# Attention before two mixture layers: the order of ScalarE's evictions, and which engines prepare the first pair of heads

## What was changed

For the first pair VectorE copies the Q rows and ScalarE the K rows as soon as both have landed, instead of GpSimd; K^T of that pair goes through the bank BANK_X, so that its transposes wait for no eviction. The identity is made by VectorE from a running count, its transpose and a comparison; GpSimd's affine_select is gone and a tensor_scalar on one column of ones stands in its place. ScalarE runs a tanh on one column at the beginning. In each step where c is 1, ScalarE evicts the finished x ahead of its tanh, where before the tanh (and, where there is one, the splitting of a weight piece) came first.

```diff
+        count_words, first_scalar = take(160), take(1)
...
+        def turn_bank(p, m):
+            return BANK_X if is_step(p, 0) and m == 1 else BANK_TR
...
         def _(pool):
-            pool.memset(ident, 0.0).then_inc(s_id, 1)
             pool.memset(ones_f, 1.0).then_inc(s_one, 1)
...
-            pool.wait_ge(s_id, 1)
-            pool.affine_select(out=ident, in_=ident, compare_op=ALU.not_equal, fill=1.0, base=0,
-                               pattern=[[-1, 128]], channel_multiplier=1).then_inc(s_id, 1)
+            pool.wait_ge(s_one, 1)
+            pool.tensor_scalar(first_scalar, ones_f[:, 0:1], 1.0, 1.0, ALU.mult, ALU.mult)
...
-                if c < 2 and pair_live(P + 2):
+                if c < 2 and pair_live(P + 2) and not is_step(P + 2, 0):
...
         def _(act):
-            act.wait_ge(s_con, 3)
+            act.wait_ge(s_one, 1)
+            act.activation(abs_out[:, 0:1], ones_f[:, 0:1], ACT.Tanh)
+            act.wait_ge(s_qkl[0], 32)
+            act.activation(qk_rows[1][0:TP], loaded[0][0:TP, 1].rearrange("p (h c d) -> p c h d", h=2, c=NC), ACT.Copy).then_inc(s_rows, 1)
...
+                if c == 1 and pair_live(P - 2):
+                    wait(act, s_PV, NC * (P - 1))
+                    out = xT_pair[...]
+                    act.activation(out, psum[:, BANK_X, 0:S].rearrange("p (u t) -> p u t", u=2), ACT.Copy).then_inc(s_X, 1)
                 if chunk_live(g + 3):
                     slot, n = (i + 3) % 4, blocks(i + 3)
                     wait(act, s_S, g + 4)
                     wait(act, s_PT, g)
+                    if is_step(g + 3, 0):
+                        act.wait_ge(s_con, 3)
                     act.activation(prob[slot][:, 0:n], psum[:, BANK_S:BANK_S + n, 0:S], ACT.Tanh, scale=rcap_t).then_inc(s_T, 1)
                 if splits_at(it, i, part):
                     win_hi(split_piece_of(it, i))
-                if c == 1 and pair_live(P - 2):
-                    ...
...
         def _(dve):
+            column, row = count_words[:, 0:128], count_words[:, 128:160]
+            dve.wait_ge(s_one, 1)
+            dve.tensor_tensor_scan(column, ones_f, ones_f, 0.0, ALU.add, ALU.max).then_inc(s_id, 1)
+            dve.wait_ge(s_id, 1)
+            dve.transpose(row, column[:, 0:32]).then_inc(s_id, 1)
+            dve.wait_ge(s_id, 2)
+            for a in range(4):
+                part = slice(32 * a, 32 * a + 32)
+                dve.tensor_scalar(ident[part], column[part], row[part, 0:1], 32.0 * a, ALU.subtract, ALU.is_equal).then_inc(s_id, 1)
+            dve.wait_ge(s_qkl[0], 32)
+            dve.tensor_copy(qk_rows[0][0:TP], loaded[0][0:TP, 0].rearrange("p (h c d) -> p c h d", h=2, c=NC)).then_inc(s_rows, 1)
...
-                    dve.tensor_copy(kT[(i // NC + 1) % 2], psum[:, BANK_TR, 0:S]).then_inc(s_kT, 1)
+                    dve.tensor_copy(kT[(i // NC + 1) % 2], psum[:, turn_bank(P + 1, 1), 0:S]).then_inc(s_kT, 1)
...
                 def turn_qk(m):
-                    wait(pe, s_rows, 2 * (P + 2) + m + 1)
-                    if m == 0:
+                    if is_step(P + 2, 0):
+                        pe.wait_ge(s_rows, 2)
+                    else:
+                        wait(pe, s_rows, 2 * (P + 2) + m + 1)
+                    if is_step(P + 2, 0):
+                        pass
+                    elif m == 0:
                         wait(pe, s_kT, P + 2)
                     else:
                         wait(pe, s_qT, P + 3)
```

More of the change, by code:

```diff
@@ L636, in step @@
                 g, P, c = 2 * NC * it + i, 2 * it + i // NC, i % NC
+                if c == 1 and pair_live(P - 2):
+                    wait(act, s_PV, NC * (P - 1))
+                    out = xT_pair[:, bass.ds((P - 2) // 6, 1), :, bass.ds((P - 2) % 6, 1), :].rearrange("p b u k t -> p (b u) (k t)")
+                    act.activation(out, psum[:, BANK_X, 0:S].rearrange("p (u t) -> p u t", u=2), ACT.Copy).then_inc(s_X, 1)
                 if chunk_live(g + 3):
@@ L643, in step @@
                     win_hi(split_piece_of(it, i))
-                if c == 1 and pair_live(P - 2):
-                    wait(act, s_PV, NC * (P - 1))
-                    out = xT_pair[:, bass.ds((P - 2) // 6, 1), :, bass.ds((P - 2) % 6, 1), :].rearrange("p b u k t -> p (b u) (k t)")
-                    act.activation(out, psum[:, BANK_X, 0:S].rearrange("p (u t) -> p u t", u=2), ACT.Copy).then_inc(s_X, 1)
                 if chunk_live(g + 2):
@@ L1368, in _ @@
             pe.wait_ge(s_one, 1)
-            pe.wait_ge(s_id, 2)
+            pe.wait_ge(s_id, 6)
             def step(it, i, part):
@@ L1417, in turn_qk @@
                     for cc in range(NC):
-                        last = pe.transpose(psum[:, BANK_TR, cc * TP:(cc + 1) * TP], qk_rows[m][0:TP, cc].rearrange("p h d -> p (h d)"),
+                        last = pe.transpose(psum[:, turn_bank(P + 2, m), cc * TP:(cc + 1) * TP], qk_rows[m][0:TP, cc].rearrange("p h d -> p (h d)"),
                                             ident[0:TP, 0:TP])
```

## The computation

```python
# q, k, v: (4, 12, 448, 64)
scores = scale * np.matmul(q, k.transpose(0, 1, 3, 2))
scores = cap * np.tanh(scores / cap)
scores = scores - np.max(scores, axis=-1, keepdims=True)
attn = np.exp(scores)
attn = attn / (np.sum(attn, axis=-1, keepdims=True) + 1e-09)
x = np.matmul(attn, v)                      # then to (1792, 768)
...
h = np.maximum(x @ w_in, 0.0)               # w_in (768, 2048)
y = (h * h) @ w_out                         # w_out (2048, 768)
...
# then every token goes to one of 8 experts with two matmuls each
```

## Baseline

| what | value |
|---|---|
| median of the runs | 1107.17 us |
| the profiled execution's own time | 1108.04 us |
| its span in the trace | 1106.3 us |
| TensorE busy | 1042.9 us (94%) |
| VectorE busy | 828.0 us (75%) |
| ScalarE busy | 599.2 us (54%) |
| GpSimd busy | 201.2 us (18%) |
| P*V matmuls (line 1398) | 93.1 us busy, 18.9 us idle before them |

### One profiled run, no edit

How to read it: one execution, slowest core, us unless ns; L and a number is a source line. 1 busy time by engine, 2 the same in 40 slices (tenths; PEclk the granted TensorE clock), 3 DMA queues, 4 the chain that set the end, 5 groups by cost and what they waited for, 6 DMA issues and landing times.

```text
span 1106.3 us, 24810 instructions
## 1 busy us (share of the span) xinstructions
PE 1042.9 (94%) x9468; PEld 846.1 (76%) x9468; DVE 828.0 (75%) x1678; ACT 599.2 (54%) x948; POOL 201.2 (18%) x322
## 2 busy tenths in 40 slices
PE   4999999899989999999999999999995999999996
PEld 1444444444449899999999999999994988888885
DVE  2989998999995965666586665566667899999971
ACT  3877777888865433323362111111326688777881
POOL 1534443444340000000000000000002132122201
PEclk9999999999999999999999999999996999999999
DMA  3561111212006000000150000002265566777401
GB/s 78 164 182 50 50 58 43 59 50 66 18 17 229 1 3 1 2 1 1 31 200 24 4 27 27 26 27 100 67 229 168 181 259 256 274 276 266 164 14 50
DMA packets 56996, 103.53 MB, mean 94 GB/s; under 512 B 6224, under 2 KB 34640, under 8 KB 56912
## 3 DMA queue, kind: packets, MB, share of 16 engines
q1 hardware_dynamic: 54352, 91.33, 24.4%
q0 software_dynamic: 2560, 11.01, 3.3%
HBM read 91.32 MB, written 11.01 MB: 93 GB/s over the span
## 4 chain that ended last, share of the span: by engine, by line
PE 83%; DVE 6%; issue 4%; ACT 4%; DMA 1%; POOL 1%; ACTq 1%; SPq 0%; DVEq 0%; POOLq 0%
PE psum L1516 20%; PE psum L1449 20%; PE psum L1650 10%; PE psum L1636 9%; PE psum L1387 6%; PE psum L1398 6%; PE psum L1407 4%; PE psum L1565 2%; DVE arena L950 2%; PE psum L1418 1%; ACT arena L652 1%; PE psum L1536 1%; PE psum L1618 1%; PE psum L1460 1%; ACT arena L647 1%
## 5 line engine op out<-in xcount | busy, mean ns | idle before, releaser
L1516 PE MATMUL psum<-arena 128*128 128x224 f16 x2304 | 232.3, 259 | 0.0
L1449 PE MATMUL psum<-arena 128*128 128x224 f16 x2304 | 223.7, 259 | 0.0
L1449 PEld LDWEIGHTS psum<-arena 128*128 128x128 f16 x2304 | 220.0, 98 | 2.9 <-issue 1.5
L1516 PEld LDWEIGHTS psum<-arena 128*128 128x128 f16 x2304 | 215.8, 98 | 1.0 <-issue 0.2
L525 POOL TENSOR_SCALAR arena<-arena 128x448 f32<-128x448 f32 x168 | 107.8, 652 | 178.8 <-DVE arena L932 178.7
L1650 PE MATMUL psum<-arena 128*112 128x384 f16 x768 | 127.1, 326 | 0.4 <-issue 0.4
L652 ACT ACTIVATE arena<-arena 128x448 f32<-128x448 f32 x168 | 125.7, 750 | 0.3 <-DVE arena L952 0.3
L1407 PEld LDWEIGHTS psum<-arena 128*112 128x112 f32 x672 | 71.7, 135 | 67.4 <-issue 53.3
L641 ACT ACTIVATE arena<-psum,arena 128x896 f32<-128x896 f32 x96 | 87.8, 914 | 63.9 <-PE psum L1387 63.6
L1650 PEld LDWEIGHTS psum<-arena 128*112 128x112 f16 x768 | 99.3, 130 | 24.8 <-issue 0.8
L1636 PE MATMUL psum<-arena 128*128 128x224 f16 x1152 | 114.5, 262 | 3.5 <-DVE arena L1300 2.0
(11 more groups left out here) (222 smaller groups left out, 1304.9 us busy)
## 6 DMA issues: line engine op xcount, KB each, us to landing
arena<-moe_w SPq DMA_DIRECT2D x16, 3072.0 KB, 12.4
arena<-moe_w_out SPq DMA_DIRECT2D x32, 384.0 KB, 3.8
arena<-moe_w_in SPq DMA_DIRECT2D x16, 384.0 KB, 5.4
arena<-q SPq DMA_DIRECT2D x24, 224.0 KB, 2.9
arena<-k SPq DMA_DIRECT2D x24, 224.0 KB, 3.1
arena<-v SPq DMA_DIRECT2D x24, 224.0 KB, 2.6
y_rows<-arena SPq DMA_DIRECT2D x16, 336.0 KB, 3.2
arena<-y_rows,arena POOLq DMA_INDIRECT x16, 4.5
```

What stands on the lines that cost most here:

```text
L1449: last = pe.matmul(out, w_split[:, f, z, k * 128:(k + 1) * 128], x[u % 2][:, k, :], start=(k == 0 and m == 0), stop=(k == KD - 1 and m == 2))
L1516: last = pe.matmul(out, w_split[:, k, z, m * 128:(m + 1) * 128], g[u][:, k, :], start=(k == 0 and j == 0 and (0 < u < NU - 1 or m % 2 == 0 ...
```

## Timing with the edit

Run time went down by 1.5%.

The change made the kernel faster by 1.5%: the median fell from 1107.22 to 1090.43 us (four runs each, 1106.67 to 1107.72 and 1089.84 to 1090.95). The ratio is 0.9847, 95% interval 0.9836 to 0.9859.

A forecast was written before the change was run, and what follows sets the result against it. TensorE was taken to bound the attention, VectorE the stage with the measuring. 1107.2 less 5 (start) and 9 (order: 2, 6 and 1) gave 1093.2, stated as 1094 us; 8 times in 10 between 1089.5 and 1100.

The forecast's parts named there:

- the start: Before the first scores: without GpSimd, table load and shared bank in the chain, scores at about 11.3 us, 5 us earlier.
- the stage with the splitting: Pairs where VectorE splits the weights: of TensorE's 8.3 us wait for the eviction of x, 6 us gained.
- the stage with the measuring: Pairs where VectorE also measures the weights: VectorE becomes the bound, so of some 5 us only 2 us gained.
- "issue" of 2.70 us: At the start: 2.70 us passing between the landing of K's first rows at 7.84 us and GpSimd's affine_select.
- The early pairs: First attention pairs: x evicted ahead of the tanh gives 1 us.
- The rival: All 24 pairs: delayed tanh and row maximum cost 0.3 us each, start lost to slow TensorE; about 1110 us, slower 0.03.

## Looking back

### Why the prediction was right in direction and too small

The measured 16.8 us have two causes. The larger is the order: TensorE no longer idles in front of P*V (the product of the probabilities with V) until ScalarE has evicted x, 18.9 us of idle time before and 0.7 after. With the eviction of x ahead of the tanh, alone, the kernel took 1097.2 us, 10.1 less than before. The other is the start: the first scores no longer wait for GpSimd and ran at 7.80 us instead of 16.42. With the new start alone the kernel took 1099.7 us, 7.6 less.

The forecast was 1094 us, between 1089.5 and 1100; 1090.4 is inside, close to the lower end, and partly by luck. Two terms of the sum were too small by 2.6 us each (the start by medians, the stage with the splitting by the traces), and one was too large by 2.5 (the stage with the measuring). Had that one given the 2 us counted for it, the kernel would have taken about 1088 us, an estimate (1090.4 less 2.5) that lies below the range.

**The start: forecast 5 us, measured 7.6 by medians, 8.6 between the two traces.** The mechanism was right: GpSimd's copies, the table load and the shared bank stood in a row before the first scores, and the change took all three out. The forecast had the first scores at about 11.3 us; they ran at 7.80, and 3.4 of these 3.5 us are one number. Mis-sized was the arrival of the data, and by a misreading: the prediction took the "DMA arena<-k" that the chain of waits shows, landing at 7.84 us, for the first pair's K. Its issue at 2.75 us gives it away, for that is the fourth load of rows, the second pair's K; the first pair's K was issued at 1.29 us and landed 3.2 us later. The rows lay ready from 4.5 us on. What held everything was GpSimd, which made the copies and the identity; its first operation behind its memsets began at 10.58 us in the trace before and between 8.97 and 10.92 us in the other six traces (the changed kernel and five variants), whether it was affine_select or a tensor_scalar on one column. With the copies given back to GpSimd and the rest of the change left in, the first scores ran at 14.08 us instead of 7.80 and the kernel took 1095.2 us. The table load and the shared bank together were 1.7 us of the start. For the "issue" of 2.70 us the prediction looked only at what lay behind the wrong landing; GpSimd's idle time, 8.49 us, was the number to use.

The Trainium skill, in "GPSIMD Engine Reference", section 2.1 "Instruction dispatch", says that the first call to a freshly loaded kernel of GpSimd pays some 6 us that no instruction in the profile shows. The trace agrees in kind, with 7.0 to 9.0 us of unexplained idle time in the seven traces of this case, but no run here shows what GpSimd does in it, and the page speaks of kernels loaded at run time. The same skill, in "ScalarE: Activation LUTs", section "What ACT_TABLE_LOAD costs", gives about 1283 ns for the load and 1380 ns of drain beside it. The load took 1.28 us here too; a drain isn't seen, the early tanh began at 2.10 us, 0.01 us after the load's end.

**The early pairs: forecast 1 us, measured 1.3** for the two pairs ahead of the measuring, 12.40 us each before and 11.77 after. A pair's length here and below is the time from ScalarE's eviction of its predecessor's Q^T to that of its own; pairs count from 0.

**The stage with the measuring: forecast 2 us gained, measured 0.5 lost.** These are pairs 6 to 13, in which VectorE also measures the maxima of the weights (100.3 us before, 99.4 after), and pair 14, in which all engines wait for the weights' scale (16.56 and 17.98). That VectorE would become the bound was right, and is shown: with VectorE measuring only a quarter of each piece of the weights (0.35 us for a reduction instead of 0.95) pairs 6 to 13 took 11.77 us each, and the kernel 1082.0 us; with that and the old order they took 12.5 us, and the kernel 1097.7. But the size was wrong, and a step was missing. The eight pairs became only 0.9 us shorter together. The share of 92% that the forecast used is that of 120 to 200 us, in which pair 14 lies; over pairs 6 to 13 alone VectorE was busy for 95.2 us of 100.3, so it left less room (stretch and length, busy times of TensorE's matmuls and weight loads, VectorE, ScalarE and GpSimd, granted clock, share and GB/s of the DMA):

```profile
70.10:170.40 100.30, 94.69 (x546) 45.29 (x546) 95.22 (x183) 77.66 (x162) 44.02 (x72) 1.00 0.25 71
```

TensorE first ran ahead (two pairs at 11.8 us) and then fell into VectorE's pace. And at the end of the stage TensorE has to wait until VectorE has worked off its queue and delivered the weights' last maximum: that wait grew from 1.2 to 2.3 us (before, then after):

```profile
PE psum L1436 <- DVE arena L895: 1.2, 1, 1.2
```

```profile
PE psum L1463 <- DVE arena L917: 2.3, 1, 2.3
```

From about its end on TensorE ran longer at half its clock. These are stretches of the changed kernel, with the same columns:

```profile
162.00:166.00 4.00, 1.09 (x6) 0.50 (x2) 3.11 (x8) 1.17 (x4) 1.25 (x2) 0.80 0.00 0
166.00:171.00 5.00, 4.92 (x16) 2.16 (x16) 3.55 (x8) 2.94 (x6) 1.80 (x3) 0.50 0.01 3
171.00:174.00 3.00, 3.00 (x18) 1.34 (x16) 1.91 (x4) 2.07 (x3) 1.80 (x3) 0.96 0.28 76
```

and this is the kernel before at the same place:

```profile
174.00:179.00 5.00, 4.02 (x16) 2.36 (x18) 3.73 (x12) 2.50 (x5) 1.81 (x3) 0.71 0.02 3
179.00:182.00 3.00, 2.80 (x16) 1.15 (x12) 1.91 (x5) 1.53 (x4) 1.81 (x3) 0.92 0.29 72
```

In 162 to 166 us TensorE is busy for 1.09 us of 4; then its matmuls run at 0.50, the 1.2 GHz level, for five us, where the kernel before had 0.71 on average: about 6.8 us at 0.50 in all, against 3.4. The pair took 17.98 us against 16.56. That the engine falls to half rate when it has idled and comes back once it is kept busy is also what the Trainium skill says in "TensorE: Matmul & The Clock Gate", section "What's actually happening"; the trace agrees, with the clock at 0.50 behind the idle time. Of these 1.4 us about 1.0 go with the clock: with the first pair's copies given back to GpSimd and all else as changed, the wait for the last maximum was 2.3 us too, but only 3.4 us were spent at 0.50, and pair 14 took 16.98 us, 1.0 less. The other 0.4 us are left for the longer wait. The 0.5 us lost are not firm either. In this trace pairs 6 to 14 together became 0.5 us longer than before, in that with only the order changed they stayed the same (116.86 and 116.81), and in that with the first copies by GpSimd they became 0.5 us shorter (116.35). What holds for all three is that the forecast 2 us did not come.

**The stage with the splitting: forecast 6 us, measured 8.6.** These are pairs 15 to 23, 116.7 us before and 108.1 after. Mis-sized was the wait that the order removes. The prediction took the 8.3 us that the list of TensorE's waits puts under ScalarE's eviction and discounted it for VectorE. But in front of the same P*V matmuls the list had 1.4 us more under VectorE's copy and 0.6 under "issue" (190 to 300 us, before), and those went too: with the eviction put ahead of the tanh and nothing else changed none of the three lines was left.

```profile
PE psum L1398 <- ACT arena L647: 8.3, 7, 1.6
PE psum L1398 <- DVE arena L942: 1.4, 1, 1.4
PE psum L1398 <- issue: 0.6, 1, 0.6
```

The whole idle time in front of these matmuls, 18.9 us before and 0.7 after, was the figure to start from. The deduction for VectorE was too large: in the same 110 us after the change the scores waited 0.6 us for it and the transposes 0.7 for GpSimd. Over the whole kernel TensorE's idle time in front of scores and transposes rose from 4.2 and 2.3 to 6.3 and 6.2 us. One reason for the large wait here the prediction didn't name. It spoke only of the tanh ahead of the eviction, but in every other pair of this stage ScalarE also split a weight piece between the two, for 0.92 us. The trace before shows P*V waiting about 1.5 us where a piece was split there and 0.7 us where none was:

```profile
195.85 0.97 PE L1398 MATMUL psum<-arena 112*64 112x448 f32 x4 [1.53 <-ACT arena L647]
...
208.37 0.97 PE L1398 MATMUL psum<-arena 112*64 112x448 f32 x4 [0.68 <-ACT arena L647]
```

**The rival.** Evictions ahead of the tanh were said to delay each row maximum and so cost 0.3 us in each pair. In no stage but pair 14 did the pairs become longer; ScalarE's idle time in front of the tanh (63.9 us before, 47.1 after) paid for it, all in us over the kernel. The earlier start was not spent at TensorE's slow rate either: the first pairs' matmuls are as slow as before, and all of them are earlier. The last group of scores that took 1.76 us began at 17.08 us instead of 25.69, 8.6 us earlier.

### What to carry to other kernels

A transfer in a chain of waits has an issue time: check which of several equal loads it is before taking its landing as the earliest start, and look at the idle time of the engine that used the data. To size a wait, take the whole idle time in front of the group of instructions, not only the line with the expected name. And where a second engine is nearly full, time won by the first in a stretch is a lead, which the next point where both must meet takes back, and a clock that falls during that wait can make it a loss.

### What the runs showed of the hardware that was not expected

GpSimd's first operation behind its memsets began at 10.58, 9.48, 9.37, 8.97, 10.09, 10.92 and 10.19 us in seven traces of kernels whose GpSimd programs began nearly alike. Where the first work waits for GpSimd, this moves the start: between the two traces with the old start its first operation differs by 1.21 us and the eviction of pair 3's Q^T by 1.17. Where other engines do that work it doesn't: the first Q^T was evicted at 6.23 to 6.42 us in all four kernels with the new start, while GpSimd began anywhere from 8.97 to 10.92. How much of it reaches the time of the whole is not shown. The twelve times of the kernel before, its profiled execution included, lie within 1.4 us (1106.67 to 1108.04), and the four of the changed kernel within 1.1 (1089.84 to 1090.95).

Where all engines wait for the scale of the weights, the same wait for the last maximum was followed by a half clock of different length. TensorE waited 2.3 us in the changed kernel and as long in the one whose first copies were given back to GpSimd. The clock of 0.50 lasted from about 164.4 to 171.2 us in the first and only from about 173.1 to 176.6 us in the second (read from stretches of 1 us, by the share of each at 0.50):

```profile
168.00:173.00 5.00, 1.96 (x11) 0.89 (x10) 4.10 (x12) 1.25 (x5) 1.90 (x4) 1.00 0.00 0
173.00:177.00 4.00, 4.00 (x15) 1.53 (x13) 3.48 (x7) 3.23 (x7) 1.86 (x4) 0.57 0.02 4
```

These rows are of the second kernel (stretch and length, busy times of matmuls, weight loads, VectorE, ScalarE and GpSimd, granted clock, share and GB/s of the DMA). Read the same way, the seven traces give, in order of the time at 0.50:

| kernel | wait for the last maximum, us | time at 0.50, us | pair 14, us |
|---|---|---|---|
| measuring a quarter, tanh first | 0.8 | 0 | 14.57 |
| measuring a quarter | 0.7 | 3.4 | 15.37 |
| before | 1.2 | 3.4 | 16.56 |
| changed, tanh first | 1.5 | 3.4 | 16.89 |
| changed, first copies by GpSimd | 2.3 | 3.4 | 16.98 |
| before, x evicted first | 2.1 | 6.8 | 18.03 |
| changed | 2.3 | 6.8 | 17.98 |

Two pairs of rows have nearly the same wait and differ in the clock: 0.7 and 0.8 us (15.37 against 14.57; these two ran on different chips), and 2.3 and 2.3 us (17.98 against 16.98). In them 3.4 us more at the half clock cost 0.8 and 1.0 us. So the length of a wait alone doesn't tell what it costs.
